# Attention opening by pairs of heads, whole-head loads, split window loads and fewer unread products

**Trace summary.** One profiled execution on the slowest core, in us unless ns is written; L12 is line 12 of the kernel. 1 busy time (PEld: TensorE's weight loads), 2 busy tenths in 40 slices (PEclk: granted clock), 3 DMA queues, 4 the chain that ended last, 5 costly groups with the idle time before them and its releaser, 6 DMA issues.

```text
span 903.5 us, 19231 instructions
## 1 busy us (share of the span) xinstructions
PE 849.1 (94%) x7220; PEld 756.0 (84%) x7220; DVE 636.1 (70%) x1715; ACT 319.5 (35%) x1009; POOL 145.4 (16%) x186
## 2 busy tenths in 40 slices
PE   7899999862899999999999999999999999999996
PEld 7577778651798899899889888998898899899995
DVE  4687879558889867876786567668767866875332
ACT  2566767632453341143134112421331242143111
POOL 4754646310000200110020001100200110010001
PEclk9899999985799999999999999999999999999998
DMA  7667561033652320430142021303400430340000
GB/s 163 150 151 193 132 164 51 16 96 111 202 181 87 116 90 2 125 118 1 57 124 67 1 85 50 116 1 95 126 22 1 142 101 1 94 152 1 1 1 35
DMA packets 122676, 77.27 MB, mean 86 GB/s; under 512 B 64280, under 2 KB 105240, under 8 KB 122584
## 3 DMA queue, kind: packets, MB, share of 16 engines
q1 hardware_dynamic: 119416, 65.83, 26.5%
q0 software_dynamic: 3168, 10.23, 3.7%
HBM read 66.59 MB, written 9.44 MB: 84 GB/s over the span
## 4 chain that ended last, share of the span: by engine, by line
PE 67%; DVE 9%; issue 2%; ACT 0%; POOL 0%; DVEq 0%; POOLq 0%; ACTq 0%
PE banks L967 21%; PE banks L968 19%; PE banks L969 19%; PE banks L988 2%; PE banks L972 2%; PE banks L973 1%; DVE neg L1364 1%; PE banks L976 1%; PE banks L1017 1%; DVE w1s L1444 1%; DVE wout L1444 1%; DVE onehot L1317 1%; DVE hid L1372 1%; DVE win L1444 1%; DVE act L1366 0%
## 5 line engine op out<-in xcount | busy, mean ns | idle before, releaser
L1546 ACT CAST hid<-act 128x256 fp32r<-128x256 f32 (+1 forms) x128 | 55.5, 434 | 335.8 <-DVE act L1366 328.1
L967 PE MATMUL banks<-xy,win 128*128 128x256 f32 (+1 forms) x448 | 136.2, 304 | 2.1 <-DVE act L1366 2.1
L969 PE MATMUL banks<-xy,win 128*128 128x256 f32 (+1 forms) x448 | 132.7, 296 | 0.0
L968 PE MATMUL banks<-xy,win 128*128 128x256 f32 (+1 forms) x448 | 132.6, 296 | 0.0
L1364 DVE TENSOR_SCALAR neg<-banks,alph 128x256 f32<-128x256 f32 (+1 forms) x128 | 66.1, 516 | 90.5 <-PE banks L969 76.3
L967 PE MATMUL banks<-wout,hid 128*128 128x512 f32 x288 | 117.0, 406 | 0.6 <-DVE hid L1372 0.4
L968 PE MATMUL banks<-wout,hid 128*128 128x512 f32 x288 | 113.5, 394 | 0.0
L969 PE MATMUL banks<-wout,hid 128*128 128x512 f32 x288 | 112.8, 392 | 0.0
L1581 POOL DMA_INDIRECT rows<-x_rows,id_new x24 | 23.7, 985 | 499.5 <-DVE id_new L1325 494.6
L561 ACT ACTIVATE prob<-banks,nbias 96x102 f32<-96x102 f32 (+1 forms) x256 | 85.9, 350 | 22.4 <-DVE nbias L474 12.6
L967 PEld LDWEIGHTS banks<-xy,win 128*128 128x128 f32 x448 | 85.4, 191 | 6.1 <-DVE act L1366 3.1
(11 more groups left out here) (216 smaller groups left out, 1863.1 us busy)
## 6 DMA issues: line engine op xcount, KB each, us to landing
raw<-in_moe_w SPq DMA_DIRECT2D x128, 256.0 KB, 3.6
qn<-in_q SPq DMA_DIRECT2D x48, 96.0 KB, 2.6
kn<-in_k SPq DMA_DIRECT2D x48, 96.0 KB, 2.5
vn<-in_v SPq DMA_DIRECT2D x8, 576.0 KB
x_rows<-xs SPq DMA_DIRECT2D x24, 192.0 KB, 2.1
raw<-in_moe_w_in SPq DMA_DIRECT2D x16, 256.0 KB, 3.5
raw<-in_moe_w_out SPq DMA_DIRECT2D x16, 256.0 KB, 3.4
vw<-in_v SPq DMA_DIRECT2D x16, 204.0 KB
```

The lines of the kernel that those rows point to most:

```text
L967: nc.tensor.matmul(out_ap, a_hi, b_hi, start=start, stop=False)
L968: nc.tensor.matmul(out_ap, a_lo, b_hi, start=False, stop=False)
L969: return nc.tensor.matmul(out_ap, a_hi, b_lo, start=False, stop=stop)
L1546: nc.scalar.copy(hid[:, (FC + j) % 3, 0, 0:CHUNK[k]], act[:, j % 2, 0:CHUNK[k]]).then_inc(h_hi, 1)
```

**Timings so far.**

- time, median of 3 runs: 903.95 us (902.13 to 904.32)
- profiled execution, its own time: 905.23 us
- its span: 903.5 us
- PE busy: 849.1 us (94%)
- DVE busy: 636.1 us (70%)
- ACT busy: 319.5 us (35%)
- POOL busy: 145.4 us (16%)
- mean granted clock of PE, share of full: 0.969
- last copy of logits from PSUM: starts at 196.16 us

**Task.**

```python
def _attn_ref(q, k, v):
    factor = 4
    scale = 1.0 / np.sqrt(D)
    def sm_attn(qq, kk, vv):
        s = scale * np.matmul(qq, kk.transpose(0, 1, 3, 2))
        ...
        return np.matmul(a, vv)
    q_d, k_d, v_d = (t.reshape(B, H, S // factor, factor, D).mean(axis=3) for t in (q, k, v))
    out_up = np.repeat(sm_attn(q_d, k_d, v_d), factor, axis=2)
    mask = np.abs(pos[:, None] - pos[None, :]) < factor
    scores = np.where(mask, scale * np.matmul(q, k.transpose(0, 1, 3, 2)), -1000000000.0)
    ...
    return out_up + np.matmul(softmax(scores), v)

# experts: logits = x @ w_gate; tokens taken in order of logit, at most N // 8 per expert;
# out[mask] = relu(x[mask] @ w1[e]) @ w2[e]
# then: h = x @ w_in; (max(h, 0) + alpha * min(h, 0)) @ w_out
```

**Change tried.** q and k of the first batch come in with one transfer for each head, pair by pair (each pair has semaphores of its own), and the first half of v comes ahead of the last pair. The later batches too load q and k by whole heads: 16 transfers for a batch, where there were 24. Each window load of v (up to 102 positions) is split into one of 96 positions and one of the rest. In the first batch each turn is a product with `turn_and_sum`, 96 x 120: an identity and, beside it, 24 columns that sum four positions each; DVE and ACT copy the sums out, and the "pool" steps of that batch are gone. The opening's steps are one pair for each turn of the list, with the maxima earlier in the list and the v sums at other steps. The routing's constants are made behind the masks instead of at the start. `pe_fill` falls from 18 to 9 at the start and is gone from the units; `pe_dense` ahead of the scores is left for items 4 and 5 alone, and ahead of the flips it is gone from the local items of batches two to four.

```diff
             self.steps += [("qk", b, (t, hp, c)) for t, c in units]
-            if units[-1] == (1, 1):
+            if b > 0 and units[-1] == (1, 1):
                 self.steps.append(("pool", b, hp))
...
             b, s = t // NI, t % NI
-            first = {-LAG: (0, 1), 1 - LAG: (2,), 2 - LAG: (3,)}.get(t, ())
-            for hp in first:
-                qk(0, hp, all_four)
+            if t == 0:
+                self.steps += [("flip", t, 0), ("flip", t, 1)]
+            if t + LAG < HP:
+                qk(0, t + LAG, all_four)
             if 0 <= t + LAG < NU:
...
                 self.steps.append(("exp", t + LAG - 1, 0))
-            if 0 <= t < NU:
+            if 0 < t < NU:
                 self.steps += [("flip", t, 0), ("flip", t, 1)]
+            if t <= 0:
+                self.steps.append(("max", t + LAG, 0))
             if 0 <= t + LAG - 1 < NU:
                 self.steps.append(("normalize", t + LAG - 1, 0))
-            if t in (1 - LAG, 2 - LAG):
-                self.steps += [("pool_v", 0, 3 * (t + LAG - 1) + stage) for stage in range(3)]
-            if 0 <= t + LAG < NU:
+            if t in (1 - LAG, 3 - LAG):
+                self.steps += [("pool_v", 0, 3 * (t + LAG - 1) // 2 + stage) for stage in range(3)]
+            if 0 < t and t + LAG < NU:
                 self.steps.append(("max", t + LAG, 0))
...
     mask = sb("mask", [T, 3, 4, W], BF16)
+    FOURS = T + T // FACTOR
+    turn_and_sum = sb("turn_and_sum", [T, FOURS], F32)
     ident, ident16 = consts["ident"], consts["ident16"]
...
-        heads = slice(half * H // 2, (half + 1) * H // 2)
         for dst, src in ((qn, q), (kn, k)) if part is None else (((qn, q), (kn, k))[part],):
-            for r in range(R):
-                e.dma_start(dst[:, r, heads], src[b, heads, r * T:(r + 1) * T].rearrange("h p d -> p h d")
-                            ).then_inc(qk_in[half], 16)
+            for h in range(half * H // 2, (half + 1) * H // 2):
+                e.dma_start(dst[:, :, h], src[b, h].rearrange("(r p) d -> p r d", p=T)).then_inc(qk_in[half], 16)
+    def load_first_qk(e, hp):
+        for t, (dst, src) in enumerate(((qn, q), (kn, k))):
+            for h in range(2 * hp, 2 * hp + 2):
+                e.dma_start(dst[:, :, h], src[0, h].rearrange("(r p) d -> p r d", p=T)).then_inc(qk_first[t][hp], 16)
...
             lo, hi = (PAD if j == 0 else 0), (W - PAD if j == NT - 1 else W)
-            s0 = j * T - PAD + lo
-            e.dma_start(vw[lo:hi, b % 2, j, :].rearrange("p (h d) -> p h d", h=H),
-                        vt[b, s0:s0 + hi - lo]).then_inc(vw_in[b % 2], 16)
+            for a, z in ((lo, lo + T), (lo + T, hi)):
+                e.dma_start(vw[a:z, b % 2, j, :].rearrange("p (h d) -> p h d", h=H),
+                            vt[b, j * T - PAD + a:j * T - PAD + z]).then_inc(vw_in[b % 2], 16)
...
     def sync(e):
-        load_qk(e, 0, 0)
-        load_qk(e, 0, 1)
+        for hp in range(HP - 1):
+            load_first_qk(e, hp)
         load_v(e, 0, 0)
+        load_first_qk(e, HP - 1)
         load_v(e, 0, 1)
...
         t, hp, c = unit
-        if (t, c) == (0, 0) and hp % (HP // 2) == 0:
-            e.wait_ge(qk_in[hp // (HP // 2)], 16 * 2 * R * (b + 1))
+        if b == 0 and c == 0:
+            e.wait_ge(qk_first[t][hp], 16 * 2)
+        elif (t, c) == (0, 0) and hp % (HP // 2) == 0:
+            e.wait_ge(qk_in[hp // (HP // 2)], 16 * H * b)
         pe_bank_free(e, "qk", b, unit)
         bank = pF[PLAN.place["qk", b, unit] % RING]
-        if b == 0:
-            pe_fill(bank, 1)
+        if (b, unit) == (0, (0, 0, 0)):
+            e.wait_ge(fours_made, 2)
         for x in range(R // 2):
+            if b == 0:
+                last = nc.tensor.matmul(bank[:, x * FOURS:(x + 1) * FOURS],
+                                        (qn, kn)[t][:, c * (R // 2) + x, 2 * hp:2 * hp + 2, :].rearrange("p h d -> p (h d)"),
+                                        turn_and_sum[:], start=True, stop=True)
+                continue
             last = nc.tensor.transpose(bank[:, x * T:(x + 1) * T], (qn, kn)[t][:, c * (R // 2) + x, 2 * hp:2 * hp + 2, :].rearrange("p h d -> p (h d)"),
...
         if u == 0:
-            e.wait_ge(consts["fixed_made"], consts["ones_at"])
-        if 2 <= u <= LAG + 2:
+            e.wait_ge(consts["ones_made"], 1)
+        if HP <= u <= LAG + 2:
             pe_dense(psum[:, 512 * 7:512 * 8], 3)
...
         if kind == "pooled":
-            e.wait_ge(pooled_qk, b * HP + x + 1)
+            e.wait_ge(pooled_qk, (b + 1) * HP + x + 1 if b else 2 * (x + 1))
             for a in range(2):
...
             if x == 0:
-                e.wait_ge(pooled_qk, b * HP + HP)
+                e.wait_ge(pooled_qk, (b + 2) * HP)
             if u == HP:
+                for c in range(2):
+                    wait_emptied(e, "qk", 0, (1, HP - 1, c))
                 e.wait_ge(masks_made, 1)
...
         bank = pF[PLAN.place["flip", u, g] % RING]
-        if g == 0:
+        if g == 0 and (b == 0 or kind == "pooled"):
             pe_dense(bank, 1)
...
             if x == 0:
-                e.wait_ge(vw_in[b % 2], 16 * NT * (b // 2 + 1))
+                e.wait_ge(vw_in[b % 2], 16 * 2 * NT * (b // 2 + 1))
             e.wait_ge(summed, b * NT + x)
...
         e.wait_ge(consts["made"], consts["n_made"])
-        pe_fill(pF[0], 18)
+        pe_fill(pF[0], 9)
         for kind, u, x in STEPS:
...
         dst = qT[:, b % 2, hp, :] if t == 0 else kT[:, b % 2, hp, PAD:PAD + S]
+        if b == 0:
+            return engine_copy(dst[:, c * (S // 2):(c + 1) * (S // 2)].rearrange("p (x n) -> p x n", n=T), first_bank(unit)[:, :, 0:T],
+                               SCALE if t == 0 else None)
         return engine_copy(dst[:, c * (S // 2):(c + 1) * (S // 2)], pF[PLAN.place["qk", b, unit] % RING][:, 0:S // 2],
...
         return nc.vector.tensor_scalar(dst, src, scale, None, ALU.mult)
+    def first_bank(unit):
+        return pF[PLAN.place["qk", 0, unit] % RING][:, 0:R // 2 * FOURS].rearrange("p (x n) -> p x n", n=FOURS)
+    def pool_first(e, engine_copy, unit):
+        t, hp, c = unit
+        e.wait_ge(flipped, PLAN.flipped("qk", 0, unit))
+        part = (qdT, kdT)[t][:, 0, hp, c * HALF:(c + 1) * HALF].rearrange("p (x n) -> p x n", n=T // FACTOR)
+        copied = engine_copy(part, first_bank(unit)[:, :, T:FOURS], SCALE if t == 0 else None)
+        if t == 1:
+            copied.then_inc(pooled_qk, 1)
...
     def vector(e):
+        e.wait_ge(consts["made"], 2)
+        nc.vector.tensor_copy(turn_and_sum[:, 0:T], ident[0:T, 0:T]).then_inc(fours_made, 1)
+        nc.vector.tensor_reduce(turn_and_sum[:, T:FOURS], ident[0:T, 0:T].rearrange("p (m r) -> p m r", r=FACTOR), AX.X, ALU.add
+                                ).then_inc(fours_made, 1)
         nc.vector.memset(kT[:, :, :, 0:PAD], 0.0).then_inc(pads_made, 1)
...
             if kind == "qk" and x[2] == 0:
+                if u == 0:
+                    pool_first(e, dve_copy, x)
                 empty_qk(e, dve_copy, u, x).then_inc(emptied_dve, 1)
...
             if kind == "qk" and x[2] == 1:
+                if u == 0:
+                    pool_first(e, act_copy, x)
                 empty_qk(e, act_copy, u, x).then_inc(emptied_act, 1)
...
-    def gpsimd(e):
+    def gpsimd(e, make_fixed):
         band = consts["pool_steps"]
...
         nc.gpsimd.memset(consts["spare"][:], 0.0).then_inc(masks_made, 1)
+        make_fixed(e)
         for kind, u, x in STEPS:
...
     g.iota(f["row_at"][:, 2, :], pattern=[[0, E]], base=1, channel_multiplier=1, allow_small_or_imprecise_dtypes=True).then_inc(made, 1)
-    n, tiles, at, cut_at = 8, NT * T // TILE // B, 0, 0
-    for t in ("ones", "segment", "before"):
+    n, tiles, at, cut_at = 7, NT * T // TILE // B, 0, 0
+    for t in ("segment", "before"):
         g.memset(f[t][:], 1.0).then_inc(made, 1)
...
                 n += 1
-            make_route_consts(nc, e, fixed, T, NT, E, J, TILE, SLOTS, B, fixed_made)
-            attn["gpsimd"](e)
+            nc.gpsimd.memset(fixed["ones"][:], 1.0).then_inc(ones_made, 1)
+            attn["gpsimd"](e, lambda e: make_route_consts(nc, e, fixed, T, NT, E, J, TILE, SLOTS, B, fixed_made))
             moe["gpsimd"](e)
...
```

More of the change, by code:

```diff
@@ L165, in attention @@
     qk_in = [sem("qk_in0"), sem("qk_in1")]
+    qk_first = [[sem(f"{t}_first{hp}") for hp in range(HP)] for t in "qk"]
+    fours_made = sem("fours_made")
     vn_in, wg_in = [sem("vn_in0"), sem("vn_in1")], sem("wg_in")
@@ L1675, in attention_then_experts @@
     NT = B * S // T
-    N_CONSTS = 12 + len(set(DIGIT_BITS)) + 2 * B
+    N_CONSTS = 11 + len(set(DIGIT_BITS)) + 2 * B
     with ExitStack() as whole, ExitStack() as first:
@@ L1696, in attention_then_experts @@
         psum = [banks[:, 512 * i:512 * (i + 1)] for i in range(8)]
-        ident_made, fixed_made = sem("ident_made"), sem("fixed_made")
+        ident_made, ones_made, fixed_made = sem("ident_made"), sem("ones_made"), sem("fixed_made")
```

(2 more changed lines are left out.)

**Estimate beforehand.** The prediction took the opening as bound first by arrival of q and k, the steady stretch as having no idle TensorE, and the experts as bound by TensorE: 903.95 - 8 (opening) - 3.5 (removed products) = 892.5 us, range 887 to 899 us.

**Outcome.** The edit hardly moved the run time (-0.43%).

| | before | changed |
|---|---|---|
| median | 903.09 us (901.28 to 907.64, 15 runs) | 900.4 us (895.78 to 912.39, 15 runs) |
| ratio | | 0.9957 (95% interval 0.9938 to 0.9977) |
| profiled execution, its own time | 905.23 us | 896.45 us |
| its span | 903.5 us | 894.7 us |
| mean granted clock in it | 0.969 | 0.974 |

By the ratio the kernel became 0.43% faster, 3.9 us; the medians of all 15 executions differ by 2.7 us. 892.5 us had been forecast, with a range of 887 to 899 us. The profiled execution of the changed kernel is one of its quickest, and that of the kernel before is above its median, so the traces show more of a gain, 8.8 us.

A forecast was written before the change was run, and what follows sets the result against it.

The forecast's parts named there:

- the removal's term: Steady local items: 18 unread products go, each delaying the next by 0.22 us; 4.0 us at most, 3.5 us counted.
- the opening's: First 196 us: earlier q and k, sums from the same product and faster window loads together give 8 us.
- the steady stretch has no idle TensorE, so each removed product gives 0.22 us, 3.5 us in all: Steady stretch: TensorE busy 20.00 of 20 us, so removing 18 unread products gains 3.5 us.
- The first pair of heads was to be there at about 6 us: Opening: pair 0 is half the bytes awaited until 9.32 us, so it arrives at about 6 us.
- The first normalization on GpSimd at about 14 us: Opening: the first softmax no longer queues behind three pairs, so normalization starts at about 14 us, not 23.18.
- The sums of v at about 16: Opening, GpSimd: once v has landed, its sums come at about 16 us.
- The fourth pooled item was to leave GpSimd 8 us earlier: Opening: with earlier normalization and v sums, the fourth pooled item leaves GpSimd some 8 us earlier.
- the opening is bound by the arrival of q and k: Opening: transfers bind first; pairs arrive at about 6, 9 and 12 us, the fourth near 17.
- The 1.5 us of VectorE for each pair: Opening: sums of q and k come from the turn's product, taking about 1.5 us of VectorE off each pair.
- the rival in which the new opening loses more of the clock: Opening: lower clock for 15 us more, work 13 us longer, 906 us in all; chance of slower 0.02.
- They were to take about half of 16.11 us: Window loads: six took 16.11 us of queue; about half if 96 rows go at the pace of q and k.
- a late v: Opening: v landing late was one allowance in the range of 887 to 899 us.

**Why the prediction was wrong: TensorE did not bound the local items.**

**The main cause.** The change made the kernel 0.43% faster (ratio 0.9957, 3.9 us of 903.09), where 11.5 us had been forecast. Its opening and its loads gain about 5.6 us, while the removal of 18 unread products from the local items of batches two to four gives no measured gain, and probably takes some of that back. With the removal alone the kernel took 904.93 us beside 903.92 us (ratio 1.0004, 0.9988 to 1.002); with all of the change but the removal, 898.62 us beside the same 903.92 us (ratio 0.9938, 0.9919 to 0.9957). Of the 7.6 us that are missing, the removal's term thus accounts for 3.5 us and the opening's for 2.4; the remaining 1.7 us are what the removal seems to take back, and lie within the intervals.

**The failed step: "the steady stretch has no idle TensorE, so each removed product gives 0.22 us, 3.5 us in all".** It read PE's busy time of 20.00 in 20 us as TensorE being the limit. The ends of the matmuls are modelled and lie over the starts of the next: the unread product at 102.14 us is drawn 0.39 us long, and the next product starts 0.22 us behind its start. So the column can be full where the engine has slack: from 80 to 100 us it read 20.00 us also in a kernel whose local items came 0.36 us closer together (below), and 19.59 us in the kernel before. The Trainium skill's page "Perfetto Trace Analysis", section "Identifying the Most-Contended Engine", says that the matmul busy share is not a good measure of how close TensorE is to its roofline. The traces agree: 18 fewer products shortened the 101 us of these items by 0.6 us, in the kernel before and in the changed one alike. Six of the 18 stood in the last batch, where even the column had room, 4.11 of 5 us from 165 to 170 us; the forecast took off 0.5 us for that. The bound was a ring of ScalarE and VectorE: exponentials, reciprocals, the next item's maxima, the next exponentials, 4.05 us around in the turn from 88.02 us. Putting the maxima ahead of the reciprocals, and nothing else, brought three local items from 11.60 to 10.51 us and the kernel from 904.21 to 900.34 us, with all unread products in place. The 0.22 us between the start of a product and that of the next was right as a cost of PE's queue; that it was a cost of the path was not checked against what ended PE's next wait, which at 92.09 and 96.38 us, with and without the product, was ScalarE's exponentials.

**What the removal costs.** The forecast named a lower clock as a risk for the opening only, with 906 us. A second trace of the changed kernel (899.36 us) shows the granted clock at 0.50 of full, 1.2 GHz, from 165 to 170 us, in the last batch, behind 5 us in which PE was busy for 2.95 us and waited for 0.87 and 1.18 us, and low again before the attention ended (0.55 from 185 to 190 us); from the scores of its fifth local item of that batch to the last logits it took 25.6 us instead of the 22.9 us of the first trace. With the product back in the six local items of the last batch the median was 897.55 us beside 899.34 us for the changed kernel on the same chip. The 1.8 us are not firm, since the intervals overlap (0.9904 to 0.9951 and 0.9928 to 0.9962). For the clock there is more: 14 of the changed kernel's 27 executions had a mean clock of 0.969 or lower (nine of the first 15, which had no kernel with the products beside them, and five of the 12 that had), and none of the 12 with the products back in the last batch or in all three was under 0.971. That makes the removal the probable cause of the lost clock; the products are no guarantee, since a traced execution with the six back was at 0.67 from 185 to 190 us. The Trainium skill's page "TensorE: Matmul & The Clock Gate", section "A second HAM failure mode: psum-queue depth-cycling", tells of another kernel whose clock went back and forth between its two levels because TensorE was often idle for a moment between groups of products. The second trace is in keeping with that: the two waits were for ScalarE's exponentials, and neither for a transfer. But the first trace had the same two waits and kept its clock, so what decided between them stays open.

**The opening: 8 us forecast, 5.6 measured together with the loads (3.9 to 7.3); only the first pair was bound by its transfers.** The first pair of heads was to be there at about 6 us: its turn started at 5.83. The first normalization on GpSimd at about 14 us: 15.68. The sums of v at about 16: 16.93. The fourth pooled item was to leave GpSimd 8 us earlier: it was 4.6 us, 31.2 against 35.8 us. The second step that failed is "the opening is bound by the arrival of q and k". It held for the first pair. After it no turn in the trace waits for a transfer; each of the first three pairs goes through turn, copies and scores in 3.9 to 4.0 us, and the fourth stands behind the first flips (the turning of the first item's probabilities) and VectorE's copies of them, which holds ScalarE's exponentials of the third item to 22.85 us though its maxima were made by 19.5. This part is read from the trace; no run moved that pair. The 1.5 us of VectorE for each pair were mis-sized too: the sums took 0.75 and 0.74 us before, and the copies that replace them take 0.23 us each, so 1.0 us came off.

The clock seems to be a part of the opening's gain, one that the forecast did not have. All three traces with the old opening had it low from 40 to 50 us (0.58, 0.50 and 0.59), none of the five with the new one; of these, three had it at 0.66 from 35 to 40 us and two at full. At the first local item the changed kernel was 5.5 us ahead, at the sixth 8.5 us. So the rival in which the new opening loses more of the clock came in no trace; why the old one lost it, and how much of the 5.6 us this is, stays open. With more unread products in the changed opening the fourth item's scores came 4 us later and the kernel took 901.11 us (ratio 0.997, 0.995 to 0.9991); no gain from them is seen, and a loss is not shown.

**The windows of v: shorter, but by a third and not by half.** They were to take about half of 16.11 us: the split transfers of the first batch took 10.41 us. Those of the later batches took 6.46, 9.29 and 8.66 us where they had taken 9.53, 14.04 and 14.72. The Trainium skill's page "DMA: Bandwidth & Descriptors", section "Why a DMA increments its semaphore by 16 and not by 1", says that a transfer is spread over the largest number of engines up to 16 that divides its outer sizes. By that rule 102 rows go to six engines and 96 rows to 16; the trace agrees in direction. No run here split the windows alone, so their share of the 5.6 us stays open.

**The range** of 887 to 899 us had its upper end above the whole of the change without the removal (898.62 us), but not above the changed kernel, because both terms erred to one side. It gave room for a late v and for the clock, none for a removal that gives nothing.

**What to carry to other kernels.**

A TensorE column that is full is no proof that TensorE bounds: follow one item's wait around the engines until it closes, and take the ring's time (here 4.05 us) before pricing anything removed from a queue. Unread products in a stretch that another ring bounds cost little (18 of them 0.6 us here), and removing them may cost clock in some executions. Where VectorE makes both the reciprocals of one item and the maxima of the next, the maxima that the other engine waits for belong first.

**What the runs showed of the hardware.**

The 15 executions of the changed program differed in mean granted clock, 0.951 to 0.975, and in time by 16.6 us (895.78 to 912.39 us), the time by and large rising as the clock fell: 896.45 us at 0.974, 901.8 at 0.968, 904.9 at 0.963, 908.75 at 0.954. At the same load in the last batch, PE busy for 2.95 of 5 us with waits of 0.87 and 1.18 us in them, one execution of the changed kernel kept the full clock and another fell to 1.2 GHz. A comparison of two traces alone would have given this change 8.8 us.
